# Attention's loads with a limit of three under way from the fourth unit on

## What was changed

From unit 3 on (`u > 2`, the fourth unit), each of the four loads of a unit first waits until the load that was started three places ahead of it has landed. `w` is the unit before, `NP` is 4 and `NK` is 3. The keys by feature wait for the queries of the unit before, the queries for its keys by position, the keys by position for its values, and the values for this unit's keys by feature. No load is added, removed or moved in the order; the loads of weights between the units are not counted.

```diff
+
+                w, paced = u - 1, u > 2
+                if paced:
+                    sp.wait_ge(d_q[w % NP], 16 * (w // NP + 1))
                 sp.dma_start(a_k[:, i, :], kT[b, p]).then_inc(d_k[i], 16)
                 if u > 3:
                     sp.wait_ge(s_ob, u - 3)
+                if paced:
+                    sp.wait_ge(d_kt[w % NK], 16 * (w // NK + 1))
                 sp.dma_start(a_q[:, p, :, :].rearrange("p c t -> p (c t)"), qT[b, p]).then_inc(d_q[p], 16)
...
                 if u >= NK:
                     sp.wait_ge(s_kd, 2 * (u - NK + 1))
+                if paced:
+                    sp.wait_ge(d_v[w % NP], 16 * (w // NP + 1))
                 first = NC - 2 if u in TURNED else 0
                 sp.dma_start(a_kt[0:C, i, first:NC - 1, :], ktok[b, p][:, first:NC - 1, :]).then_inc(d_kt[i], 16)
+                if paced:
+                    sp.wait_ge(d_k[i], 16 * (u // NK + 1))
                 sp.dma_start(a_v[0:C, p, :, :], vtok[b, p]).then_inc(d_v[p], 16)
```

## The program it belongs to

```python
# q, k, v: (4, 8, 576, 64)
scores = scale * np.matmul(q, k.transpose(0, 1, 3, 2))
Dmat = np.where(rel >= 0, gamma[:, None, None] ** rel[None, :, :], 0.0)
attn = np.matmul(scores * Dmat[None], v)
x = np.ascontiguousarray(attn.transpose(0, 2, 1, 3)).reshape(2304, 512)

xn = x / np.sqrt(np.mean(x * x, axis=-1, keepdims=True) + 1e-06) * rms_g
g = xn @ w_gate                                  # 512 -> 1536
x = (g * (1 / (1 + np.exp(-g))) * (xn @ w_val)) @ w_out

h = x @ w_in                                     # 512 -> 2048
g = np.where(h >= 1, h, np.where(h <= -1, 0.0, (h + 1) ** 2 / 4))
out = g @ w_out2
```

## The kernel as it stood

| | us |
|---|---|
| median of 3 runs (lowest to highest) | 856.27 (856.15 to 857.33) |
| the profiled execution's own time | 859.27 |
| its span in the trace | 857.5 |
| TensorE busy | 845.9 (99%) |
| TensorE weight loads busy | 812.8 (95%) |
| VectorE busy | 674.6 (79%) |
| ScalarE busy | 509.5 (59%) |
| GpSimd busy | 162.4 (19%) |

### One profiled run, no edit

How to read it: one execution, slowest core, us unless ns; L and a number is a source line. 1 busy time by engine, 2 the same in 40 slices (tenths; PEclk the granted TensorE clock), 3 DMA queues, 4 the chain that set the end, 5 groups by cost and what they waited for, 6 DMA issues and landing times.

```text
span 857.5 us, 17375 instructions
## 1 busy us (share of the span) xinstructions
PE 845.9 (99%) x7036; PEld 812.8 (95%) x7036; DVE 674.6 (79%) x933; ACT 509.5 (59%) x775; POOL 162.4 (19%) x107
## 2 busy tenths in 40 slices
PE   8998999999999999999999999999999999999998
PEld 6888999999999999999999999999999888998887
DVE  5787976577964866988768899766667989999996
ACT  4665754545754566545334579877778944555552
POOL 1335164444954665000000000000000000000000
PEclk9999999999999999999999999999999999999999
DMA  9993133333334533552250103342446564444441
GB/s 261 259 259 93 51 105 105 106 106 105 105 106 129 166 127 118 196 169 81 86 166 15 37 28 132 124 148 111 161 150 219 189 216 142 129 124 143 128 129 69
DMA packets 109439, 113.43 MB, mean 132 GB/s; under 512 B 7344, under 2 KB 86128, under 8 KB 109360
## 3 DMA queue, kind: packets, MB, share of 16 engines
q1 hardware_dynamic: 109360, 112.33, 41.7%
HBM read 74.55 MB, written 37.75 MB: 131 GB/s over the span
## 4 chain that ended last, share of the span: by engine, by line
PE 91%; DVE 3%; DMA 2%; issue 1%; ACT 1%; SPq 0%; DVEq 0%; ACTq 0%
PE pair L838 17%; PE pair L840 16%; PE pair L839 16%; PE pair L1036 8%; PE pair L1045 5%; PE pair L928 5%; PE pair L930 5%; PE pair L929 5%; PE pair L764 2%; PE pair L1003 2%; PE pair L1002 2%; PE pair L1004 2%; PE pair L776 1%; PE pair L712 1%; PE pair L1040 1%
## 5 line engine op out<-in xcount | busy, mean ns | idle before, releaser
L838 PE MATMUL pair<-xc,wc 128*128 128x288 f32 x672 | 199.3, 297 | 0.0
L839 PE MATMUL pair<-xc,wc 128*128 128x288 f32 x672 | 198.2, 295 | 0.0
L840 PE MATMUL pair<-xc,wc 128*128 128x288 f32 x672 | 197.6, 294 | 0.0
L1208 ACT ACTIVATE cp<-pair 128x576 f32<-128x576 f32 x160 | 103.6, 647 | 150.4 <-PE pair L840 142.8
L2189 POOL TENSOR_TENSOR wc<-wt,wc 128x512 fp32r<-128x512 f32 x78 | 123.4, 1606 | 113.5 <-ACT wc L1135 96.3
L838 PE MATMUL pair<-xc,wr 128*128 128x288 f32 x448 | 132.8, 296 | 0.7 <-DVE wr L1652 0.3
L839 PE MATMUL pair<-xc,wr 128*128 128x288 f32 x448 | 132.2, 295 | 0.0
L840 PE MATMUL pair<-xc,wr 128*128 128x288 f32 x448 | 131.7, 294 | 0.0
L840 PEld LDWEIGHTS pair<-xc,wc 128*128 128x128 f32 x672 | 126.6, 188 | 0.0
L838 PEld LDWEIGHTS pair<-xc,wc 128*128 128x128 f32 x672 | 125.9, 187 | 0.5 <-issue 0.2
L839 PEld LDWEIGHTS pair<-xc,wc 128*128 128x128 f32 x672 | 126.2, 188 | 0.0
(11 more groups left out here) (173 smaller groups left out, 1714.4 us busy)
## 6 DMA issues: line engine op xcount, KB each, us to landing
b_scratch<-cb SPq DMA_DIRECT2D x32, 576.0 KB, 2.9
a_scratch<-cb SPq DMA_DIRECT2D x24, 576.0 KB, 2.9
y<-a_scratch SPq DMA_DIRECT2D x16, 864.0 KB, 5.9
wt<-wB SPq DMA_DIRECT2D x72, 128.0 KB, 2.8
bt<-b_scratch SPq DMA_DIRECT2D x28, 256.0 KB, 2.7
bt<-b_scratch SPq DMA_DIRECT2D x56, 128.0 KB, 3.0
a_k<-kT SPq DMA_DIRECT2D x16, 288.0 KB, 7.3
a_q<-qT SPq DMA_DIRECT2D x16, 288.0 KB, 6.6
```

What stands on the lines that cost most here:

```text
L838: pe.matmul(o, wh, xh, start=FIRST[i] and j == 0, stop=False, skip_group_check=True)
L839: pe.matmul(o, wh, xl, start=False, stop=False, skip_group_check=True)
L840: mm = pe.matmul(o, wl, xh, start=False, stop=j == 1, skip_group_check=True)
L1208: act.activation(copied(g, n)[:, :, :], pair[(X, Q, X, X)[n]][:, :, 0:HALF], ACT.Copy).then_inc(s_c, 1)
```

## A guess before measuring

TensorE was taken to be on the path through nearly all of attention's first 88 us, its idle time passed on to the end. 856.3 - 4.5 + 1 = 852.8 us, range 850.0 to 857.5 us.

## Timing with the edit

Run time went up by 0.86%.

| | us |
|---|---|
| kernel before, median of 5 runs (lowest to highest) | 856.27 (856.01 to 857.33) |
| kernel after, median of 5 runs (lowest to highest) | 863.95 (863.61 to 865.95) |
| ratio after to before, with its 95% interval | 1.0086 (1.0067 to 1.0105) |
| the profiled execution of after: own time, span | 863.68, 861.9 |

What follows compares the result with a forecast made beforehand.

Steps and rivals of the forecast that it cites:

- two stops: Later in attention, TensorE halts inside groups of like matmuls for 0.8 and 2.3 us; removing both gives 3.1 us.
- the slow stretch: Lower clock after the second halt: 0.9 us in one group of output matmuls, an estimated 0.5 in its neighbours.
- The stops inside groups: In attention, TensorE's instruction transfers stand behind loads on the DMA engines; a shorter line should bring them sooner.
- What the stops are worth: In attention, 3.1 us of TensorE halts plus the lower clock after them, 4.5 us gained in all.
- what the limit takes: Attention loads: about 4.5 us a unit, close to TensorE's pace, mostly hidden by buffers three units deep.
- the early loss: Early in attention, TensorE's wait for keys should grow by about 1 us because loads start later.
- The other side: 13 limited units arrive every 4.9 us or so, TensorE waits, stops stay: 4 us more, 860 us; slower by over 0.2%: 0.17.

Runs made afterwards that it cites:

- small loads: Kernel before with most columns of later units' attention loads left out, so another output, no limit: 852.93 us against 858.08, ratio 0.9940.

## Review

### Why the prediction was wrong

The forecast was 852.8 us, faster by 3.5; the change made the kernel slower, 863.95 us against 856.27, 7.7 us. **The main cause: three loads of 288 KB under way can't fill the DMA engines, and in the first 30 us the loads had nothing to spare.** Between 12 and 24 us the DMA engines moved 293 GB/s before and 188 GB/s after. With the limit put on units 3 to 7 alone the kernel took 864.60 us against 858.08 on the same chip, 6.5 of the 7.7 us; on units 8 to 15 alone it took 858.72 us, 0.6 more. That 0.6 us is a balance: in the changed kernel late loads cost TensorE 3.5 us of waits from 73 us on, and the kernel before has its two stops from 59 us on, 3.1 us, and the slow stretch after them.

- **What bounds the kernel.** The prediction said that what TensorE idles in attention is passed on whole. It is: in the two profiles the first product started 4.39 us later and the span grew by 4.4 us; in twelve other profiles the time from the first product to the end was 773.8 to 775.2 us. The medians differ by more, 7.7 us, because the profiled execution of before was 3.0 us above its median.
- **The stops inside groups.** It said that TensorE's instructions come late because their transfers stand behind the loads, and that a shorter line removes the stops. The instructions do come late, and the shorter line does remove the stops; that it is the loads which hold the transfers back before they start is likely but not seen. With three or four loads under way from the fourth unit on no stop of note is left inside a group, and with small loads there is none either. In the traces all 14 stops in seven profiles end 1.4 to 1.7 us after a packet of 16,384 bytes on the instruction queue. Such a packet itself takes hardly longer with full engines (1.3% of 16 engines over 60 us for 10 packets, 1.25 us each, and 1.2% for 10 with small loads); what is late is its start. With small loads it starts 101 to 131 matmuls ahead of the one that needs it, at the two stops of before 39 and 6 ahead.
- **What the stops are worth.** It took 4.5 us, 3.1 of idle time and 1.4 of slow clock, from one profiled execution. A second one has 2.9 us of stops and no slow stretch. The size of 3 us is fair; the clock's part comes and goes. What the forecast left out is that the loads take it back: with four under way the stops were gone, waits that mostly lead back to loads took 3.9 us from 20 us on, and the time was 857.11 us against 856.55.
- **The step that failed: what the limit takes.** The prediction put a round at "three loads in at best 2.9 us plus half a microsecond", 4.5 us a unit, and held it hidden by buffers three units deep, with 1 us of loss early. Two things are wrong in it. The best trip isn't the trip under load: with three under way a load took about 3.85 us, in place of the 3.4 us for a round, so that the rate was 0.885 MB in 3.85 us, 230 GB/s (a rough figure, since some loads are smaller and those of weights aren't counted), and the trace shows 231 GB/s (four such loads take 5.1 us and not 4.5). And the buffers were no reserve early on, since they were not full: TensorE was waiting for keys at 17 and 22 us in the first profile of before (1.9 us; hardly in the second, 0.2 us, so there was neither much lack nor anything to spare), and a lower rate went on to the end. The term of 1 us for the early loss measured 6.5 us, with the limit on units 3 to 7 alone.
- **A link that was left out.** Late loads also reach TensorE by way of the other engines. The chain of the changed kernel, 35 to 60 us, shows one case whole:

```profile
37.01 2.97 DMA a_kt<-ktok
...
40.48 0.52 ACT a_kd L1104
...
41.08 1.25 issue
42.33 0.39 ACT rinv L1130
...
42.74 1.06 DVE rinv L1579
...
43.85 0.76 PE pair L803 x4
44.61 0.95 PE pair L748 x20
45.56 1.92 PE pair L774 x24
```

ScalarE waits for late keys, only then loads the table of another function (the 1.25 us of issue; the timeline has a table load of 1.28 us there) and makes `rinv`, a scale for the layer behind attention; VectorE follows, and TensorE waits 1.7 us and runs the next groups slowly: 2.14, 1.49 and 1.02 us, where their like take 1.16, 1.04 and 0.80, so 1.65 us more. These 3.4 us are over half of the 6.0 us by which TensorE was behind at 48.83 us. The wait alone doesn't make the kernel slower than before: with four and six loads under way it was there too (1.6 and 1.4 us), without the slow groups.

- **The other side.** The way to a slower kernel that the prediction named (units every 4.9 us, TensorE waiting for keys) was the right one, and its time, 860 us, too small: it put 0.3 us on each of 13 units, where five units took 6.5 us, and it kept the stops, which went.

The doses fit one rule. A limit of two took 882.35 us, of four 857.11 and of six 857.26, with 856.55 before on their chip: the cost ends as soon as the loads under way fill the engines. The very first added wait, where SyncE stands 3.7 us while the line drains, costs 1.6 us alone (an interval that touches no difference), the limit of three on units 3 and 4 costs 3.0 and on units 5 to 7 2.7.

Bytes are not all of it. With most of each load left out, the limit of three still cost 2.4 us (855.31 against 852.93 us); in the profiles nearly all of that arises in the first 30 us, behind the very first added wait, when the loads ahead of it are still whole.

What stays open is what delays the start of an instruction packet when the DMA engines are full, and why the clock fell after some waits and not after others of the same length. Whether a limit of four for the last eight units really is faster (855.40 against 857.60 us, ratio 0.9949 to 0.9999) would want more runs.

### What to carry to other kernels

A limit on loads under way caps the rate at their bytes over the time from start to landing under that limit; take that time from loaded rows, not from the best one, and compare the cap with what the windows show at the tightest stretch, not with the mean need. Buffers hide a lower rate only where they are full (here they weren't in the first 30 us), so put a limit, if any, behind the stretch in which the consumer waits for loads. And before pricing a stop at its length, see a second profile: its place may be fixed while its length, and what the clock does after it, is not.

### What the runs showed that was not expected

- Two loads of 288 KB under way moved 173 GB/s, three 231, four 248 and six 243, without a limit 259. Past four the extra depth only made each load later, 4.9 us in the median with four and 7.0 with six.
- TensorE stops in the middle of like matmuls at fixed places, 124 or 125 matmuls apart or a multiple of that, for 0.3 to 2.4 us, and each time goes on 1.4 to 1.7 us after a packet of 16,384 bytes on the instruction queue. It happens in profiles with full DMA engines, and there not at every such place.
- A stop of 2.3 us was followed by windows of 4 us at a granted clock of 0.78 and 0.80 in one profile of before; after one of 2.4 us in the other the clock stayed at 1.00 in all windows. In the changed kernel a window from 44 to 48 us, after a wait of 1.7 us, had a mean of 0.62, and within it 46 to 48 us had 0.50, the level of 1.2 GHz. After waits of 1.6 and 1.4 us at the same place, with limits of four and six, it stayed at 1.00.
- The scatter differs from chip to chip: five runs of the kernel before within 1.3 us on one, 35 within 9.9 us on another.
